# Weighing the values with nine products a chunk in place of ten, from the second batch on

**Profiler page.** How to read it: one execution, slowest core, us unless ns; L and a number is a source line. 1 busy time by engine, 2 the same in 40 slices (tenths; PEclk the granted TensorE clock), 3 DMA queues, 4 the chain that set the end, 5 groups by cost and what they waited for, 6 DMA issues and landing times.

```text
span 1134.2 us, 21020 instructions
## 1 busy us (share of the span) xinstructions
PE 1100.9 (97%) x7472; PEld 1037.0 (91%) x7472; DVE 765.7 (68%) x1977; ACT 642.7 (57%) x1230; POOL 597.3 (53%) x657
## 2 busy tenths in 40 slices
PE   5998999999999999999999999999999999999998
PEld 4776899999999999999999999988999999999997
DVE  5777777677677677776711014688787877878775
ACT  5777666666566566656533335555555555555554
POOL 5888887776877686677544446322222222222222
PEclk9999999999999999999999999999999999999999
DMA  5453322122212122121010204320101001010000
GB/s 147 130 154 107 103 68 65 53 73 61 59 53 69 51 64 65 50 66 54 23 48 15 89 2 138 119 69 1 57 1 56 1 1 57 1 56 1 29 1 28
DMA packets 72969, 64.81 MB, mean 57 GB/s; under 512 B 26016, under 2 KB 58272, under 8 KB 72864
## 3 DMA queue, kind: packets, MB, share of 16 engines
q1 hardware_dynamic: 67952, 58.45, 18.2%
q10 hardware_dynamic: 4912, 5.01, 1.3%
HBM read 49.28 MB, written 13.63 MB: 55 GB/s over the span
## 4 chain that ended last, share of the span: by engine, by line
PE 83%; ACT 5%; DVE 5%; issue 3%; DMA 2%; POOL 1%; SPq 0%; POOLq 0%; ACTq 0%
PE acc L131 8%; PE acc L132 8%; PE acc L133 8%; PE hidden L131 7%; PE hidden L133 6%; PE hidden L132 6%; PE pT L949 6%; PE outs L978 3%; PE outs L979 3%; PE scores L133 3%; PE scores L131 3%; PE scores L132 3%; PE pT L131 3%; PE pT L133 3%; PE pT L132 3%
## 5 line engine op out<-in xcount | busy, mean ns | idle before, releaser
L541 POOL TENSOR_TENSOR g_lo<-g,g_hi 128x384 fp32r<-128x384 f32 x96 | 97.7, 1018 | 305.8 <-ACT g_hi L572 305.8
L131 PE MATMUL hidden<-x_hi,w_hi 128*128 128x256 f32 x576 | 171.5, 298 | 5.8 <-ACT rg L646 3.7
L515 POOL TENSOR_SCALAR probs<-probs,inv_sum,flat 128x576 f32<-128x576 f32 x144 | 120.9, 841 | 88.8 <-DVE inv_sum L795 88.4
L131 PE MATMUL acc<-g_hi,w_hi 128*128 128x256 f32 x576 | 164.1, 285 | 0.0
L132 PE MATMUL acc<-g_lo,w_hi 128*128 128x256 f32 x576 | 163.2, 283 | 0.0
L133 PE MATMUL acc<-g_hi,w_lo 128*128 128x256 f32 x576 | 163.0, 283 | 0.0
L133 PE MATMUL hidden<-x_hi,w_lo 128*128 128x256 f32 x576 | 162.8, 283 | 0.0
L132 PE MATMUL hidden<-x_lo,w_hi 128*128 128x256 f32 x576 | 162.7, 282 | 0.0
L759 DVE TENSOR_SCALAR_CACHE_REDUCE s_neg<-scores 128x576 f32<-128x576 f32 x126 | 95.1, 755 | 81.3 <-PE scores L939 80.6
L531 POOL TENSOR_TENSOR rg<-rg 128x256 f32<-128x256 f32 x144 | 105.2, 730 | 78.2 <-ACT rg L646 77.2
L536 POOL TENSOR_TENSOR g_lo<-rg,g_hi 128x256 fp32r<-128x256 f32 x144 | 113.4, 788 | 11.3
(11 more groups left out here) (116 smaller groups left out, 3098.5 us busy)
## 6 DMA issues: line engine op xcount, KB each, us to landing
k_raw<-kT SPq DMA_DIRECT2D x64, 144.0 KB, 2.9
q_raw<-qT SPq DMA_DIRECT2D x62, 144.0 KB, 3.0
y<-w_in SPq DMA_DIRECT2D x26, 256.0 KB, 2.7
y<-w_out SPq DMA_DIRECT2D x26, 256.0 KB, 3.1
x<-y ACTq DMA_DIRECT2D x9, 512.0 KB, 2.9
x_raw<-x SPq DMA_DIRECT2D x6, 768.0 KB, 5.0
out<-y SPq DMA_DIRECT2D x18, 256.0 KB, 2.4
v_raw<-v SPq DMA_DIRECT2D x32, 128.0 KB, 2.7
```

The source lines that it names most:

```text
L131: pe.matmul(out, a_hi, b_hi, start=first, stop=False, **flags)
L515: pool.tensor_scalar(probs[:, t, :], probs[:, t, :], inv_sum[:, t:t + 1], flat[:, t:t + 1], ALU.mult, ALU.add).then_inc(probs_ready, 1)
L541: pool.tensor_tensor(g2_lo[:, k % GRING, :], g2[:, k % 2, :], g2_hi[:, k % GRING, :].bitcast(F32), ALU.subtract).then_inc(g2_split, 1)
```

**Timings so far.**

| | before |
|---|---|
| time, median of three | 1136.85 us |
| the profiled execution's own time | 1136.03 us |
| its span | 1134.2 us |
| TensorE busy | 1100.9 us (97%), 7472 products |
| TensorE weight loads busy | 1037.0 us (91%) |
| VectorE busy | 765.7 us (68%), 1977 instructions |
| ScalarE busy | 642.7 us (57%) |
| GpSimd busy | 597.3 us (53%) |
| TensorE in the chain that ended last | 83% |
| granted clock, mean | 1.00 |

**Reference program.**

```python
batch, n_heads, seq, head_dim = (4, 8, 576, 64)
scores = scale * np.matmul(q, k.transpose(0, 1, 3, 2))
thresh = np.max(scores, axis=-1, keepdims=True) - tau
scores = np.where(scores >= thresh, scores, -1000000000.0)
scores = scores - np.max(scores, axis=-1, keepdims=True)
attn = np.exp(scores)
attn = attn / (np.sum(attn, axis=-1, keepdims=True) + 1e-09)
attn_out = np.matmul(attn, v).astype(np.float32)
...
x = attn_out.transpose(0, 2, 1, 3).reshape(B * S, H * D)
r = np.maximum(x @ w_in, 0.0)
x = (r * r) @ w_out
h = x @ w2_in
g = h * np.tanh(sp)          # sp = log(1 + exp(h))
out = g @ w2_out
```

**Modification.** From the second batch on, `pt_lo` holds only the first four tiles of keys. The low part of the last 64 keys, which come out of the transposes on rows 64 to 127, is written by a second subtraction to rows 0 to 63 of the fifth tile of `pt_hi`. Rows 0 to 63 of the fifth values tile are loaded with the same 64 keys' values as rows 64 to 127, by one more transfer for each head, so one product weighs both parts and the fifth product with `pt_lo` is left out. A placeholder `pt_rest` keeps the memory's layout.

```diff
--- before.py
+++ after.py
@@ -165,7 +165,8 @@
                 nc.sbuf_tensor("pt_whole1", [P, QT, 3 * P], F32) as pt_whole1:
             pt_whole = [pt_whole0, pt_whole1]
         pt_hi = early("pt_hi", [P, QT, 3 * P], F32R)
-        pt_lo = early("pt_lo", [P, QT, 3 * P], F32R)
+        pt_lo = early("pt_lo", [P, QT - 1, 3 * P], F32R)
+        early("pt_rest", [P, 3 * P])
         q_raw = early("q_raw", [P, SEQ])
         k_raw = early("k_raw", [P, SEQ])
 
@@ -370,6 +371,9 @@
                              ).then_inc(v_loaded[h % 2], 16)
                 sp.dma_start(v_raw[HD:P, h % 2, QT - 1, :], v[h * SEQ + 512:(h + 1) * SEQ, :]
                              ).then_inc(v_loaded[h % 2], 16)
+                if h >= HEADS:
+                    sp.dma_start(v_raw[0:HD, h % 2, QT - 1, :], v[h * SEQ + 512:(h + 1) * SEQ, :]
+                                 ).then_inc(v_loaded[h % 2], 16)
 
             def store(c):
                 sp.wait_ge(out_summed, c + 1)
@@ -582,7 +586,7 @@
                 copy(q_split[:, h % 2, query_columns(h)], q_raw[:, :]).then_inc(q_high, 1)
 
             def high_values(h):
-                act.wait_ge(v_loaded[h % 2], 32 * (h // 2 + 1))
+                act.wait_ge(v_loaded[h % 2], 48 * (h // 2 + 1) - 8 * HEADS)
                 if h == HEADS:
                     act.wait_ge(v_clear, 2)
                 if h >= HEADS + 2:
@@ -799,8 +803,10 @@
                 dve.wait_ge(pT_high, n + 1)
                 if n == WHOLE_TILES:
                     dve.wait_ge(out_ready, WHOLE_CHUNKS)
-                dve.tensor_tensor(pt_lo[:, :, at:at + P], pT_tile, pt_hi[:, :, at:at + P].bitcast(F32),
-                                  ALU.subtract).then_inc(pT_low, 1)
+                dve.tensor_tensor(pt_lo[:, :, at:at + P], pT_tile[:, 0:QT - 1, :],
+                                  pt_hi[:, 0:QT - 1, at:at + P].bitcast(F32), ALU.subtract)
+                dve.tensor_tensor(pt_hi[0:HD, QT - 1, at:at + P], pT_tile[HD:P, QT - 1, :],
+                                  pt_hi[HD:P, QT - 1, at:at + P].bitcast(F32), ALU.subtract).then_inc(pT_low, 1)
 
             def sum_rows(c):
                 w = CHUNK_AT[c % 4][2]
@@ -975,9 +981,9 @@
                 pe.wait_ge(v_ready, c // 2 + 1 - HEADS)
                 for k in range(QT):
                     values = v_split[:, c // 2 % 2, k, :]
-                    pe.matmul(outs[:, 0:w], values, pt_hi[:, k, at:at + w], start=(k == 0), stop=False)
-                    mm = pe.matmul(outs[:, 0:w], values, pt_lo[:, k, at:at + w], start=False,
-                                   stop=(k == QT - 1))
+                    mm = pe.matmul(outs[:, 0:w], values, pt_hi[:, k, at:at + w], start=(k == 0), stop=(k == QT - 1))
+                    if k < QT - 1:
+                        pe.matmul(outs[:, 0:w], values, pt_lo[:, k, at:at + w], start=False, stop=False)
                 mm.then_inc(out_ready, 1)
 
             def first_product(i):
```

**After the run.** New time over old: 0.9983, so close to no change.

The changed kernel takes 1134.94 us, the median of 14 runs (1133.54 to 1137.88); the kernel before takes 1136.75 us in the 14 runs beside it. The ratio is 0.9983 with a 95% interval of 0.9976 to 0.9991, so 1.9 us are gained, of 6.4 us of products that were removed. The profiled execution took 1133.88 us, with a span of 1132.1 us (1134.2 before).

The account below looks back on a forecast made before the run. The prediction took TensorE to bind from about 121 to 578 us, with VectorE's addition absorbed. It reckoned 1136.85 - 6.4 (removed products) + 0.3 (tight slots) = 1130.8 us, range 1129.3 to 1134.0.

Parts of the forecast that it names:

- within the 0.2%: Whole kernel: the case of a time within 0.2% of before, chance 0.07; faster by more had 0.88, slower 0.05.
- TensorE binds where the change acts.: From about 121 to 578 us, TensorE sets the pace: busy 149.33 of 150.00 us between 250 and 400.
- The removed products are worth 24 x 0.147 + 24 x 0.118 = 6.4 us.: Last pt_lo product of 48 chunks: 0.147 us in 320-column chunks, 0.118 in 256-column ones, all on TensorE's path.
- The two subtractions take 0.15 us more than the one.: VectorE, per tile: the pair was estimated to take 0.15 us more than the 0.81 us of the single subtraction.
- The low parts are ready 0.8 us ahead of the products that read them, so the longer subtractions are absorbed.: Slot shown: subtraction ended at 346.04, products began at 346.84; this 0.8 us of slack absorbs the addition.
- Tight slots give back 0.3 us.: Slots with little slack: an allowance of 0.3 us lost, added back to the forecast time.
- The way to the other side: longer VectorE work in its fixed order, up to 0.15 us in each of 108 tiles.: VectorE's longer pair delays row maxima, normalising and transposes: 16 us lost against 6.4 saved, 1146.6 us; slower had chance 0.05.

**Why the prediction was right in its direction and wrong in its size.**

The main cause of the small gain: removing 48 products is worth about 6 us, and about 3 us of it are given back because the second subtraction makes VectorE's mask start 0.11 us late, behind GpSimd's split of the next queries, which holds it up for 1.2 us in every second pair of heads. With that split put behind the mask, and nothing else changed, the kernel took 1131.98 us beside 1137.45 of the kernel before (ratio 0.9956, 5.0 us), where the change as made gains 1.9 us (ratio 0.9983). The time of 1134.94 us lies above the forecast range of 1129.3 to 1134.0, and the gain within the 0.2% that the forecast gave a chance of 0.07.

- *TensorE binds where the change acts.* Right. The nine slots of a pair of heads went from 38.80 to 38.26 us where nothing held the mask up.
- *The removed products are worth 24 x 0.147 + 24 x 0.118 = 6.4 us.* Right in the steady stretch: four products a pair are 0.53 us by these spacings, and 0.54 was measured. Over the whole kernel, with nine products a chunk and the second subtraction left out, the ratio of 0.9950 is 5.7 us, with an interval (4.1 to 7.4) that holds the sum.
- *The two subtractions take 0.15 us more than the one.* Right: 0.68 and 0.29 us against 0.81.
- *The low parts are ready 0.8 us ahead of the products that read them, so the longer subtractions are absorbed.* This is the step that failed. The slack was read in one slot and compared with the length of the addition alone. In slots of that kind it held: they went from 5.12 to 5.00 us, by the one removed product of 0.118. What was left out is what the added instruction does to the start of a later one. In the kernel before, the mask began 0.07 us ahead of GpSimd's split of the queries. That margin, and not the 0.8 us, was the tight one; a delay of 0.11 us used it up, and the price was not 0.11 us but a mask of 2.02 us in place of 0.81. In the five slots where it happens the slot takes 5.81 us in place of 5.25, so 5 x 0.56 = 2.8 us are lost. Between the transposes of tile 28, ahead of the stage, and those of tile 143, the last, the change needs 480.2 us, and with the split put behind the mask it needs 477.4: the same 2.8 us.
- *Tight slots give back 0.3 us.* Too small by a factor of nine against the 2.8 us, for the same reason. A tight slot as the forecast had in mind is there: in the shortest slot of each pair the transposes wait 0.13 us longer for the low parts. It costs nothing in the end, as the next slot wins it back: TensorE's wait for the rectified tile fell from 3.7 to 1.6 us over the span.
- *The way to the other side: longer VectorE work in its fixed order, up to 0.15 us in each of 108 tiles.* It named the right engine and a wrong mechanism. With ten products kept and both subtractions added the kernel was only 3.8 us slower, not 16, and with nine products and the two subtractions in the other order the full work was there and 5.1 us were gained.

Why the mask starts late: with the subtraction that reads from row 64 last, the mask starts 0.11 to 0.12 us behind the read of the row maxima's accumulator in 52 of 108 tiles, and at the same time as that read in the same tiles of the kernel before, without the second subtraction, and with the order swapped. The 52 are those in which nothing that reads SBUF stands between the shifted subtraction and the mask: 47 with the row maxima alone between them, and 5 with VectorE's copy of `y` too, which like the row maxima reads PSUM only. Where an instruction that reads SBUF stands between, the mask is in time; in the 6 tiles in which this is the split of `x` alone, the row maxima start about 0.1 us late instead. This is the model of the Trainium skill, page "VectorE: DVE Perf Modes", section "Two Vector instructions with no wait between them": an instruction whose input or output starts in another group of 32 rows than the last one used in that memory is held until all earlier instructions are done. The trace agrees: the mask that is late is always the first instruction behind the shifted subtraction to read SBUF, and with the swap, which leaves the sum of work as it was, no mask is late.

How the rest adds up: between the same two points the kernel before took 482.7 us, so the change gained 2.6 us there, and 5.4 with the split put behind the mask. Half a microsecond more went in one slot near the start of the stage, 5.47 us long in both these traces and 5.00 with the subtractions swapped; why was not tested. And the transposes of tile 28 came at 92.45 us in the trace of the change, at 91.53 before it: 0.9 us were lost in the first batch, whose instructions the change does not touch. Taken together, 6.4 less 2.8, 0.5 and 0.9 is 2.2 us, and the spans of the trace before and of the change differ by 2.1.

Of the 0.9 us, 0.76 us is one slot in which the same two engines met in the other order, as the last section shows. Such a meeting comes three times in that batch. It went the long way (VectorE's instruction 1.66 us long in place of 0.41) none of three times in the one trace of the kernel before, once in the trace of the change, with the split behind the mask, and with the order swapped, twice with ten products, and three times without the second subtraction. So it differs between kernels whose first batch is the same. Whether the changed code makes it more frequent or each execution draws it anew is open, with one trace of each kernel. It may be part of why the measured gains (5.0, 5.1 and 5.7 us, the first with an interval from 3.6 to 6.4) lie below 6.4.

**What to carry to other kernels.**

Before adding a short instruction to an engine that is off the critical path, look not only at its slack but at which other engine's instruction starts close to the next ones (here within 0.1 us). Where two engines hold each other up, the order of starts decides which of them is longer, here the mask by 1.2 us or the split by 0.6, and the margin that counts is the distance of the two starts. When a forecast saving in a periodic kernel does not come, compare the length of one period in both traces: a loss that comes in every second period only has a trigger that can be read from the two kinds. Here the instruction that shifts rows belonged ahead of the one on all rows, and not last before the instruction whose start mattered: the swap alone was worth 3.2 us (5.1 less 1.9).

**What the runs showed of the hardware that was not expected.**

The same two instructions took 0.81 and 2.04 us, or 2.02 and 1.44, according to which started first, by margins of 0.03 to 0.07 us. The lengths are not symmetric, and only one of the two lies on TensorE's path, so the order alone makes the change in time.

The first batch has another such pair, untouched by the change: VectorE's split of a part of `x` and GpSimd's split of queries. Before the change:

```profile
start us, us, engine line op out<-in xcount [idle before <-releaser]
...
52.46 1.71 POOL L504 TENSOR_TENSOR q_split<-q_raw,q_split 64x576 fp32r<-64x576 f32 x1
52.48 0.41 DVE L820 TENSOR_TENSOR x_lo<-x_raw,x_hi 128x256 fp32r<-128x256 f32 x1
...
76.49 1.71 POOL L504 TENSOR_TENSOR q_split<-q_raw,q_split 64x576 fp32r<-64x576 f32 x1
76.52 0.41 DVE L820 TENSOR_TENSOR x_lo<-x_raw,x_hi 128x256 fp32r<-128x256 f32 x1
```

And after it:

```profile
52.59 1.41 POOL L508 TENSOR_TENSOR q_split<-q_raw,q_split 64x576 fp32r<-64x576 f32 x1
52.63 1.66 DVE L826 TENSOR_TENSOR x_lo<-x_raw,x_hi 128x256 fp32r<-128x256 f32 x1
```

GpSimd is first by the records each time, by 0.02, 0.03 and 0.04 us. Yet in the first two VectorE's instruction takes 0.41 us and GpSimd's 1.71, in the third 1.66 and 1.41, and the slot that begins with the transposes 1.1 us later grows from 2.95 to 3.71 us. With ten products and both subtractions, the pair at 52.04 and 52.07 us, again 0.03 us apart, went the long way (1.41 and 1.66 us). So recorded starts within 0.03 us of each other do not tell which instruction is held up; its duration does.
